# The order of scores and products on TensorE in a chunked linear attention

**Trace summary.** How to read it: one execution, slowest core, us unless ns; L and a number is a source line. 1 busy time by engine, 2 the same in 40 slices (tenths; PEclk the granted TensorE clock), 3 DMA queues, 4 the chain that set the end, 5 groups by cost and what they waited for, 6 DMA issues and landing times.

```text
span 936.2 us, 13865 instructions
## 1 busy us (share of the span) xinstructions
PE 871.4 (93%) x5656; PEld 832.0 (89%) x5656; DVE 515.2 (55%) x929; ACT 261.2 (28%) x512; POOL 37.1 (4%) x34
## 2 busy tenths in 40 slices
PE   7886766689999999998999999999999999999998
PEld 6665655589999999998999999999999999988887
DVE  4863222357856757564566635577576675662220
ACT  4552122132311313131454533022121030223322
POOL 0123222200000000000000000000000000000000
PEclk9998777799999999999999999999999999999999
DMA  6944355521031310336466542002002003145431
GB/s 245 373 162 190 125 197 207 158 91 68 35 135 42 128 69 34 113 124 201 121 201 204 172 169 102 35 34 102 35 34 102 34 34 123 53 164 186 150 136 67
DMA packets 45343, 115.97 MB, mean 124 GB/s; under 512 B 3553, under 2 KB 28129, under 8 KB 40801
## 3 DMA queue, kind: packets, MB, share of 16 engines
q1 hardware_dynamic: 37600, 109.86, 33.7%
q10 hardware_dynamic: 7680, 5.24, 1.7%
HBM read 75.24 MB, written 39.85 MB: 123 GB/s over the span
## 4 chain that ended last, share of the span: by engine, by line
PE 85%; DMA 6%; DVE 4%; ACT 2%; issue 1%; ACTq 1%; DVEq 0%; SPq 0%
PE bank L553 26%; PE bank L555 26%; PE bank L554 26%; DMA chunk<-qkv 6%; PE bank L622 3%; PE bank L586 2%; PE bank L608 2%; DVE w_lo L996 1%; PE bank L639 1%; ACT fold_hi L758 1%; DVE xs_lo L996 1%; DVE fold_lo L996 0%; ACTq L831 0%; ACTq L802 0%; DVE piece_sum L1009 0%
## 5 line engine op out<-in xcount | busy, mean ns | idle before, releaser
L553 PE MATMUL bank<-xs_hi,m_hi 128*128 128x384 f32 x504 | 168.9, 335 | 2.7 <-DVE v_temp L1116 2.7
L555 PE MATMUL bank<-xs_hi,m_lo 128*128 128x384 f32 x504 | 168.4, 334 | 0.0
L554 PE MATMUL bank<-xs_lo,m_hi 128*128 128x384 f32 x504 | 168.4, 334 | 0.0
L553 PE MATMUL bank<-xs_hi,w_hi 128*128 128x384 f32 x448 | 150.7, 336 | 2.6 <-DVE xs_lo L996 1.9
L555 PE MATMUL bank<-xs_hi,w_lo 128*128 128x384 f32 x448 | 150.4, 336 | 0.0
L554 PE MATMUL bank<-xs_lo,w_hi 128*128 128x384 f32 x448 | 150.3, 336 | 0.0
L1116 DVE TENSOR_TENSOR temp<-temp,bank 128x384 f32<-128x384 f32 x152 | 83.3, 551 | 70.2 <-PE bank L555 70.0
L1116 DVE TENSOR_TENSOR h_set<-h_set,bank 128x384 f32<-128x384 f32 x140 | 77.4, 553 | 60.8 <-PE bank L555 59.8
L553 PEld LDWEIGHTS bank<-xs_hi,m_hi 128*128 128x128 f32 x504 | 94.6, 188 | 4.3 <-DVE v_temp L1116 4.3
L554 PEld LDWEIGHTS bank<-xs_lo,m_hi 128*128 128x128 f32 x504 | 94.6, 188 | 0.0
L555 PEld LDWEIGHTS bank<-xs_hi,m_lo 128*128 128x128 f32 x504 | 94.6, 188 | 0.0
(11 more groups left out here) (78 smaller groups left out, 1237.5 us busy)
## 6 DMA issues: line engine op xcount, KB each, us to landing
h_scratch<-h_set SPq DMA_DIRECT2D x56, 384.0 KB, 3.0
chunk<-qkv SPq DMA_DIRECT2D x20, 1024.0 KB, 6.9
h_raw<-h_scratch SPq DMA_DIRECT2D x32, 384.0 KB, 3.7
h_raw<-h_scratch SPq DMA_DIRECT2D x8, 1152.0 KB, 6.4
x_scratch<-x_out SPq DMA_DIRECT2D x8, 768.0 KB, 5.4
x_raw<-x_scratch SPq DMA_DIRECT2D x4, 1536.0 KB, 7.6
out<-o_sb SPq DMA_DIRECT2D x24, 256.0 KB, 2.2
fold_raw<-fold SPq DMA_DIRECT2D x7, 768.0 KB, 6.3
```

What stands on the lines that cost most here:

```text
L553: nc.tensor.matmul(dst, w_hi, v_hi, start=first, stop=False, skip_group_check=True)
L554: nc.tensor.matmul(dst, w_hi, v_lo, start=False, stop=False, skip_group_check=True)
L555: return nc.tensor.matmul(dst, w_lo, v_hi, start=False, stop=last, skip_group_check=True)
```

**Old kernel.**

| | before |
|---|---|
| time, median of 3 | 936.78 us |
| time of the profiled execution | 937.98 us |
| its span | 936.2 us |
| mean granted TensorE clock | 0.967 |
| PE busy | 871.4 us (93%) |
| DVE busy | 515.2 us (55%) |
| ACT busy | 261.2 us (28%) |
| POOL busy | 37.1 us (4%) |
| chunk transfers in the chain of waits | 6% of the span |

**Reference program.**

```python
# attention: B=4, H=8, S=768, D=64
for t in range(S):
    state = gamma * state + einsum('bhd,bhe->bhde', k[:, :, t], v[:, :, t])
    y[:, :, t] = scale * einsum('bhd,bhde->bhe', q[:, :, t], state)
x = y.transpose(0, 2, 1, 3).reshape(3072, 512)
x = ((x @ w1) * (x @ w2) @ w3) @ w_out                       # 512 -> 1024 -> 512
out = maximum(maximum(x @ m1, x @ m2), x @ m3) @ m_out       # 512 -> 768 -> 512
```

**Modification.** PE's scores of round i now stand directly in front of attend(i), where they stood one round earlier. VectorE's masks move with them, and its three first differences of the next stage stay between the last mask and the update behind it; that update is now that of round 11, which has none.

```diff
@@ PE @@
-            scores(0)
             for i in range(ROUNDS):
-                if i + 1 < ROUNDS:
-                    scores(i + 1)
+                scores(i)
                 attend(i)
@@ DVE @@
             dve.wait_ge(piece_split, PRODUCTS * 6)
-            mask(0)
-            for i in range(ROUNDS - 1):
-                mask(i + 1)
-                if i == ROUNDS - 2:
+            for i in range(ROUNDS):
+                mask(i)
+                if i == ROUNDS - 1:
                     for k in range(3):
                         difference(up1, 0, k)
                 new_state(i)
```

**Effect.** The edit saved 4.7% of the run time.

| | before | after |
|---|---|---|
| time, median | 936.58 us | 892.70 us (889.65 to 895.5, 4 runs) |
| ratio to before, 95% interval | | 0.9528 (0.949 to 0.9566) |
| span of the profiled execution | 936.2 us | 891.6 us |
| mean granted clock | 0.967 | 0.992 |
| PE busy | 871.4 us | 852.4 us |

The kernel is 43.9 us faster. The page of the changed kernel: the chunk transfers fall from 6% to 1% of the chain (transfers of all kinds from 6% to 2%), and GpSimd's decay of the queries is new in it, with 2%.

The account below looks back on a forecast made before the run. Attention rounds were taken as bound by a loop through a late chunk transfer; rounds of 7.5 and 8.5 us would make 88 us against 123, 35 us less: 902 us predicted, 8 times in 10 between 888 and 918 us.

Parts of the forecast that it names:

- a late chunk, not the products, bounds the rounds: Attention rounds, 67 to 190 us: PE waits for a chunk released too late; ten waits of about 4.7 us would go.
- the clock was low because of the idle time and would rise: Attention rounds: clock at 0.74 to 0.78 of 2.4 GHz from idle time; mostly the high clock expected after.
- GpSimd's decay of the queries and VectorE's masks would be exposed: Each new round: decay (1.27 us) and two masks (1.29 us), formerly hidden behind scores, cost PE 1 to 1.5 us.
- The sum: Attention rounds: 7.5 us for rounds 1 to 5, 8.5 us for 6 to 11; 88 us against 123, 35 us less.
- One product in the sum: Probs products, put at 1.1 us within a new round of about 6.5 us at the full clock.
- the stages behind move forward whole: Stages behind the attention rounds: PE bound, so they start earlier by all that the rounds gain.
- the floor by the transfers: Transfers' minimum per round: 5.3 us in the first half, 8.1 us in the second, where x stores run too.
- The way to the other side: Short waits keep 1.2 GHz, rounds reach 11.5 us, eleven take 126 us, kernel 940 us; slower had chance 0.02.

**Why the prediction held, and which terms of it were off.**

The main cause: in the kernel before, PE stood ten times, 42.2 us in all, for a chunk that was only asked for once the round just finished had released its buffer. Making the scores in front of their own round gives that transfer a whole round more; the ten waits are gone, and the idle time of PE in the rounds falls from 44.1 to 13.0 us. The same idle time had held the granted clock at 0.79 to 0.81 there; it is 0.96 in the changed kernel, and PE's busy time in the rounds falls from 83.9 to 68.3 us. The time went from 936.58 to 892.70 us.

**That a late chunk, not the products, bounds the rounds: right, its size a little off.** The ten waits were put at about 4.7 us each and a turn at 12 to 13.7 us; the trace has 3.8 to 4.8 us, 4.2 us on average (42.2 us for ten), and turns of 11.0 to 13.7 us. With a sixth chunk buffer and PE's order left alone, the kernel took 883.7 us (ratio 0.9441). With only the second batch's scores moved, it took 886.36 us. Both take most of the wait away in another manner than the change (7.6 and 7.9 us of waits for chunks are left), and both bring at least as much.

**That the clock was low because of the idle time and would rise: right, and near a half of the gain, which the prediction did not name as a term.** With 16 unused products in each wait, the kernel before took 912.93 us, with the transfer still in nine of ten turns of its loop, a granted clock of 1.00 and 44.0 us of idle time and filling where it had 44.1 us idle. Its rounds were 21.4 us shorter and the whole 23.3 us, and 20.2 us more separate it from the changed kernel. In the changed kernel itself, at a clock of 0.96, PE's busy time in the rounds without the scores of round 1 (3.5 us) is 64.8 us, 19.1 us less than before. Each round before lost about 2 us to matmuls at the lower clock (2.08 us for 1.16, 1.98 for 1.10, 2.3 to 3.0 for 1.97). By the Trainium skill, page "TensorE: Matmul & The Clock Gate", section "What's actually happening", "the default state is throttled, and activity releases the throttle"; the filled kernel agrees, at 1.00 with products that nobody uses.

**That GpSimd's decay of the queries and VectorE's masks would be exposed for 1 to 1.5 us a round: right, but it is the decay.** PE's two waits a round are 0.61 and 0.48 us. With the decay cut to a quarter of its columns a round fell from 7.23 to 6.09 us. From round 1 on the masks cost PE one wait in all, 0.45 us in round 6, which has no decay.

**The sum: the rounds were priced too long, the ones before too short.** Forecast were 7.5 us for each of rounds 1 to 5 and 8.5 us for each of rounds 6 to 11, 88 us out of 123 us before, so 35 us less. Measured, from the scores of round 1 (66.4 us) to the end of round 11's products (146.5 us), are 80.1 us: 36.3 us for rounds 1 to 5, near the 37.5 forecast, and 43.8 us for rounds 6 to 11, where 51 were forecast. Before, the same stretch took 126.7 us, to 193.1 and not 190 us. That is 46.6 us, of which 2.0 us are given back behind the rounds, which leaves the 44.6 us between the two profiled spans.

**One product in the sum was undersized.** A round at the full clock was added up to 6.5 us, with 1.1 us for the products of `probs` and the values. They take 1.90 us, and the round 7.23 us. The forecast then took 7.5 us without a term for the 1.0 us on top, so that the first half came out so close is partly luck.

**That the stages behind move forward whole: off by 2.0 us.** The last eviction of y waits behind ScalarE's splits, which wait for VectorE's first differences, and these now start at 143.78 us, behind the last masks, which the change has moved into the last round. No run moved the differences alone. The kernels fit the reading: behind the rounds PE idles 1.9 us in the kernel before and in the one with six buffers, which keep the differences where they were, and 3.8 to 4.9 us in the changed kernel and the three others that have them behind the last masks.

**The step that failed is the floor by the transfers, 8.1 us a round in the second half.** It was the share 0.62 of a 13 us window of the kernel before, which lies in a busy turn: over four turns (133.44 to 182.28 us, share 0.60) the same reckoning gives 7.3 us. And the rounds do go below 8.1 us. With the eviction of y put ahead of the key decay on ScalarE, four rounds of the second half took 7.24 us each, at a DMA share of 0.96; with six chunk buffers and the old order, four of them took 27.1 us, 6.8 us each. What made rounds long in the changed kernel was the order of ScalarE, in which the eviction of round i stands behind a decay that waits for a chunk: PE waited 2.04, 1.84 and 1.38 us for it in rounds 7, 9 and 10, which took 9.6, 7.8 and 7.3 us. The four rounds with all their products (7 to 10) took 7.97 us each on average. Round 6 has no products of queries by state and round 11 none of keys by values, and they took 5.5 and 6.3 us; the forecast had 8.5 us for them too. The kernel with the other order on ScalarE took 889.52 us against 892.70 us.

**The way to the other side did not come about.** The fear was that short new waits keep the clock at 1.2 GHz, and that the kernel takes 940 us. With gaps of 0.5 to 0.6 us the granted clock was 1.00 in rounds 2 to 6 and 8 to 11, and PE needed 6.1 us of each full round. Only round 7, with the wait of 2.04 us, had 0.82, and 7.6 us of PE's time.

**What to carry to other kernels.**

Work done one round ahead takes its inputs a round earlier too: where buffers are few, look at which transfer PE's first waiting instruction needs, when its buffer was released, and what stands behind it in the queue though it is ready. Price the waits together with the clock at which the work behind them runs, by the same rows at either level. Another buffer, or moving only the part whose input is late, can take the wait away without uncovering what the early work hid. The Trainium skill, page "DMA: Bandwidth & Descriptors", section "Rules for kernel authors", advises to issue a transfer early and to wait on it late; here the transfer was issued as early as its buffer allowed, and it was the wait that had to move or the buffer to come free earlier.

**What the runs showed of the hardware.**

- The clock also fell behind the rounds, after an idle time of only 1.93 us (with one of 1.27 us shortly before): the first row is of the kernel before, the second of the kernel with 16 unused products, where that idle time was 0.93 us (with one of 1.46 us shortly before).

```profile
199.40:203.00 3.60, 3.60 (x13) 3.30 (x13) 2.92 (x5) 1.00 (x2) 0.00 (x0) 0.54 0.19 31
```

```profile
176.00:181.00 5.00, 4.99 (x27) 4.67 (x28) 4.19 (x7) 2.34 (x5) 0.00 (x0) 1.00 0.22 50
```

- Seven waits of 0.4 to 1.5 us for chunks, at most one a round with products all around it, left the clock at 1.00 in the kernel with 16 unused products.
- An unused product of 128 rows, 64 columns of weights and 128 columns of data in 32-bit floats took 0.23 us (3.64 us for 16), the same count of products by values in the rounds 0.12 us (1.90 us for 16). These alternate between two halves of PE's columns, the unused ones stay on one; that this is the reason was not tried.
- A chunk of 1 MB landed 4.8 to 5.7 us after its issue in the kernel before, where PE waited for it; the changed kernel moves 267 to 278 GB/s in the rounds, and before it was 169 to 173.
